# Order of VectorE's low parts and sums, and order of the last pair's down units, in a fused attention and two-mixer kernel

## The edit

`tail` now holds `a_low(0, 0)`, which stood in `head` in front of `t1_low(0)`. In a turning pair `h_low(n, 0)` comes behind `combine(n, 6)` and no longer ahead of it, and the next pair's `combine(n, 1)`, which overwrites part of `h`, waits for it. In a leaving pair `ahead_low(cc + 1, 4)` comes behind `combine(n, 6)`. The order `UNITS_LAST` of the down units (tiles in twos, both halves of two tiles before the next two) is kept for the last pair of the first three chunks; the very last pair of the kernel takes `UNITS`, all six tiles of the first half and then all six of the second.

```diff
             def down(n, unit):
                 cc = chunk_of[n]
                 leaves = n + 1 in pbase
-                e, k = (UNITS_LAST if leaves else UNITS)[unit]
+                e, k = (UNITS_LAST if leaving(n) else UNITS)[unit]
...
                 if q == 1:
                     dve.wait_ge(snap_done, woven(n) + 1)
+                    if turning(n - 1):
+                        dve.wait_ge(hs_made, 2 * woven(n) - 1)
...
             def head():
-                a_low(0, 0)
                 t1_low(0)

             def tail():
                 for t in range(GT):
                     add_mix(0, t)
+                a_low(0, 0)
...
                     combine(n, 5, c12, c12, 5)
-                    h_low(n, 0)
+                    if not turning(n):
+                        h_low(n, 0)
+                    combine(n, 6, c21, c21, 3)
+                    if turning(n):
+                        h_low(n, 0)
                     if leaving(n):
                         ahead_low(cc + 1, 4)
-                    combine(n, 6, c21, c21, 3)
-                    if leaving(n):
                         ahead_low(cc + 1, 5)
```

## The program it belongs to

```python
mask = q_assign[:, :, :, None] == k_assign[:, :, None, :]
attn = softmax(np.where(mask, scale * q @ k.T, -1e9));  x = attn @ v      # (2, 768, 512)
# mixer 1                                    # mixer 2
h = x.T @ U @ V                              # h = relu(x.T @ w_tok1) @ w_tok2
u = x + h.T                                  # u = x + h.T
y = u + relu(u @ w_ch1) @ w_ch2              # y = u + relu(u @ w_ch1) @ w_ch2
```

## Baseline

| | |
|---|---|
| median of three runs | 769.96 us (767.26 to 770.82) |
| profiled execution, its own time | 769.45 us |
| span of its profile | 767.6 us |
| PE busy | 750.3 us (98%) |
| DVE (VectorE) busy | 550.3 us (72%) |
| ACT (ScalarE) busy | 386.7 us (50%) |
| POOL (GpSimd) busy | 267.4 us (35%) |
| granted TensorE clock | 1.0 over the span |
| chain that ended last | PE 85%, DVE 7%, issue 3%, ACT 2%, DMA 2% |
| last six stores | 256.0 KB each, median 2.0 us from issue to landing |
| DMA in the busy slices of these stores | 353 to 397 GB/s |
| last `add_down` before the end | two in 1.37 us from 763.82 us |

### Its profile

One profiled execution on the slowest core, in us unless ns is written; L12 is line 12 of the kernel. 1 busy time (PEld: TensorE's weight loads), 2 busy tenths in 40 slices (PEclk: granted clock), 3 DMA queues, 4 the chain that ended last, 5 costly groups with the idle time before them and its releaser, 6 DMA issues.

```text
span 767.6 us, 12480 instructions
## 1 busy us (share of the span) xinstructions
PE 750.3 (98%) x4177; PEld 675.1 (88%) x4177; DVE 550.3 (72%) x865; ACT 386.7 (50%) x702; POOL 267.4 (35%) x278
## 2 busy tenths in 40 slices
PE   7989999999999999999999999999999999999997
PEld 6878999999999898988888888888888989889886
DVE  5788999999999777676577555545955555975554
ACT  5477888888888555343354222344440344423310
POOL 1351332233677522312565213244561244423000
PEclk9999999999999999999999999999999999999999
DMA  8926354444534013422111022111201111341002
GB/s 253 232 95 154 93 123 109 111 119 100 128 92 120 1 56 109 140 90 73 56 56 56 23 80 64 56 56 56 82 29 56 55 56 56 92 155 55 28 29 82
DMA packets 64043, 66.65 MB, mean 87 GB/s; under 512 B 6400, under 2 KB 53824, under 8 KB 64000
## 3 DMA queue, kind: packets, MB, share of 16 engines
q1 hardware_dynamic: 64000, 66.09, 30.6%
HBM read 42.27 MB, written 4.72 MB: 61 GB/s over the span
## 4 chain that ended last, share of the span: by engine, by line
PE 85%; DVE 7%; issue 3%; ACT 2%; DMA 2%; SPq 1%; POOL 0%; DVEq 0%; ACTq 0%
PE bank L1255 27%; PE bank L1233 22%; PE back L779 7%; PE front L675 4%; PE back L797 4%; PE back L799 4%; PE front L678 4%; PE bank L1174 2%; PE bank L1159 2%; PE bank L1205 2%; DVE h L1590 1%; PE bank L1185 1%; PE back L808 1%; SPq L286 1%; PE front L699 1%
## 5 line engine op out<-in xcount | busy, mean ns | idle before, releaser
L1395 ACT ACTIVATE qT_hi<-h 128x768 fp32r<-128x768 f32 x52 | 44.0, 846 | 227.9 <-DVE h L1590 173.4
L1255 PE MATMUL bank<-w_hi,kT_hi 128*128 128x512 f32 x336 | 133.2, 396 | 0.0
L1255 PE MATMUL bank<-w_lo,qT_hi 128*128 128x512 f32 x336 | 132.6, 395 | 0.0
L1255 PE MATMUL bank<-w_hi,qT_hi 128*128 128x512 f32 x336 | 131.6, 392 | 0.9 <-DVE kT_hi L1580 0.7
L1233 PE MATMUL bank<-bc_hi,a_hi 128*128 128x384 f32 x364 | 122.9, 338 | 1.9 <-DVE h L1590 1.9
L1233 PE MATMUL bank<-bc_lo,a_hi 128*128 128x384 f32 x364 | 122.5, 337 | 0.0
L1233 PE MATMUL bank<-bc_hi,a_lo 128*128 128x384 f32 x364 | 121.9, 335 | 0.0
L1580 DVE SCALAR_TENSOR_TENSOR kT_hi<-h,qT_hi 128x768 fp32r<-128x768 f32 x52 | 60.3, 1159 | 66.7 <-ACT qT_hi L1395 66.7
L1067 POOL TENSOR_TENSOR a_raw<-a_raw 128x256 f32<-128x256 f32 x26 | 23.9, 918 | 237.5 <-DMA a_raw<-in_moe_w_ch_dram 237.5
L1590 DVE TENSOR_TENSOR h<-bank,h 128x384 f32<-128x384 f32 x130 | 69.5, 551 | 45.6 <-PE bank L1233 45.5
L632 DVE TENSOR_TENSOR pT_lo<-back,pT_hi 128x384 fp32r<-128x384 f32 x192 | 97.8, 551 | 5.9 <-ACT pT_hi L531 3.0
(11 more groups left out here) (164 smaller groups left out, 1400.1 us busy)
## 6 DMA issues: line engine op xcount, KB each, us to landing
a_raw<-in_moe_w_ch_dram SPq DMA_DIRECT2D x56, 256.0 KB, 3.2
w_raw<-in_moe_w_ch_dram SPq DMA_DIRECT2D x56, 256.0 KB, 2.7
Q<-qT_hi SPq DMA_DIRECT2D x64, 96.0 KB, 2.2
K<-kT_hi SPq DMA_DIRECT2D x64, 96.0 KB, 2.2
q_raw<-in_q_dram SPq DMA_DIRECT2D x8, 384.0 KB, 6.1
k_raw<-in_k_dram SPq DMA_DIRECT2D x8, 384.0 KB, 7.3
Q<-qT_lo SPq DMA_DIRECT2D x32, 96.0 KB, 2.1
K<-kT_lo SPq DMA_DIRECT2D x32, 96.0 KB, 2.1
```

The source lines that it names most:

```text
L1255: last = nc.tensor.matmul(acc[k][:, :], y[hs_at(n)][:, e, k * P:(k + 1) * P], w[n % 2][:, e, :], start=(start and i == 0), stop=(stop and ...
L1395: nc.scalar.activation(hs_hi[0][:, e, :], h[:, e, :], ACT.Relu).then_inc(hs_hi_made, 1)
```

## Forecast, written ahead of the run

PE is busy for 98% of the span, so only its few waits can be won: 2.9 us (turning and leaving pairs) + 1.15 (head) + 0.85 (end) = 4.9 us. Forecast 765.2 us, range 763.5 to 767.8.

## On the chip

Run time went down by 0.67%.

| | before | after |
|---|---|---|
| median | 769.62 us (767.26 to 770.82, 7 runs) | 763.88 us (762.81 to 764.99, 7 runs) |
| ratio after to before | | 0.9933, 95% interval 0.9919 to 0.9947 |
| span of the profiled execution | 767.6 us | 761.7 us |

(The median of before is over more runs than the table ahead of the prediction has.) The kernel is faster by 0.67%, 5.7 us.

A forecast was written before the change was run, and what follows sets the result against it.

The forecast's parts named there:

- TensorE has nothing but these few waits to lose, and what is won stays won: Whole kernel: PE is busy 98% of the span, only few waits (4.0 us listed) can be won; nothing later swallows it.
- A wait costs the distance between the starts of two matmuls less the normal distance: PE's waits: in the turning pair, starts 0.74 us apart against about 0.17 make the cost 0.57 us, not 0.40.
- 2.9 us for the six sums: Three turning and three leaving pairs: waits for a `combine` vanish, 0.57 us per turning and some 0.4 per leaving pair.
- 0.85 us for the last pair: Kernel's end: PE needs the second `h_low` at the seventh unit instead of the third, gaining 0.85 us.
- In the turning pair `h_low` behind the sum still ends in time: Turning pairs: with the sum put ahead, `h_low` still ends about 0.7 us before its down unit.
- In the leaving pair 1.49 us of low part stand in front of the sum for nothing: Leaving pairs: 1.49 us of `ahead_low` no longer stands ahead of the sum; its own reader comes much later.
- The head wins nearly all of `a_low`'s 1.20 us, 1.15 us: Head: `t1_low` moves up by 1.20 us, `a_low` fits VectorE's idle time, and 1.15 us reaches the first group.
- The stores at the end may form a backlog of some tenths: Kernel's end: six 256 KB stores need about the 0.7 us between tiles, so a backlog of some tenths is possible.
- The way to no gain: Bunched stores queue at the end and slowed `h_low` becomes PE's new wait in turning pairs, ending at about 771 us.

## Looking back

### Why the prediction was right

Predicted were 765.2 us (763.5 to 767.8), measured 763.88. The main cause of the measured 5.7 us is that TensorE no longer pauses behind VectorE in seven places, and pauses 1.1 us less in an eighth. The seven are three turning pairs (in which the next chunk's input is transposed), three leaving pairs (the last of each of the first three chunks) and the kernel's last pair; the eighth is the start of the first layer's low-rank token mixing. The largest part is the order of the sums in the turning and leaving pairs: with that order alone the kernel took 766.15 us against 769.38, and its trace puts the gain of this edit at 3.2 us. With `a_low` moved behind the mix sums alone (767.97 us) it is 1.1 us by the trace, with the last pair's order alone (767.95 us) 1.0 us. Their sum, 5.3 us, is the 5.3 us that the trace of the whole change shows in the places of the edits.

- *TensorE has nothing but these few waits to lose, and what is won stays won.* Right. Between the places of the edits the lead of the changed kernel over the one before doesn't move, except for 0.26 us given back in the two places behind a leaving pair where the second layer's token mixing starts (`token_first`). TensorE needs there a low part that GpSimd makes (`stage_low`), before and after:

```profile
409.37 2.14 POOL L1077 TENSOR_TENSOR kT_hi<-x,qT_hi 128x512 fp32r<-128x512 f32 x1 [4.29 <-ACT qT_hi L1380]
```
```profile
406.93 2.15 POOL L1077 TENSOR_TENSOR kT_hi<-x,qT_hi 128x512 fp32r<-128x512 f32 x1 [4.29 <-ACT qT_hi L1380]
```

  Before, it ended at 411.51, 0.58 us ahead of the matmul that reads it (412.09). After, it ends at 409.08 and the matmul starts at 409.22, right behind it. GpSimd's part starts from a sum of VectorE (`add_down`), which came 2.44 us earlier than before, while TensorE was 2.94 us earlier. In both traces VectorE works without a break from the leaving pair's first `h_low` to that sum, so it keeps the lead with which it came, and the 0.47 us that TensorE wins in the leaving pair don't reach it. In the kernels that leave the leaving pairs as they were, nothing is given back there.
- *A wait costs the distance between the starts of two matmuls less the normal distance; 2.9 us for the six sums, 0.85 us for the last pair.* Right in mechanism, too small in size: this is the term that was mis-sized. They measured 3.46 us (0.68 and 0.47 us for a turning and a leaving pair) and 0.96 us. What was left out is the restart: the distance to the matmul after the next is longer than normal too. The rows of the kernel before show it at the three kinds of pause:

```profile
370.49 0.44 PE L1233 MATMUL bank<-bc_hi,a_hi 128*128 128x384 f32 x1 [0.40 <-DVE h L1590]
370.77 0.34 PE L1233 MATMUL bank<-bc_lo,a_hi 128*128 128x384 f32 x1
```
```profile
401.71 0.34 PE L1233 MATMUL bank<-bc_hi,a_lo 128*128 128x384 f32 x1
402.27 0.41 PE L1233 MATMUL bank<-bc_hi,a_hi 128*128 128x384 f32 x1 [0.22 <-DVE h L1590]
402.52 0.34 PE L1233 MATMUL bank<-bc_lo,a_hi 128*128 128x384 f32 x1
```
```profile
756.28 0.39 PE L1255 MATMUL bank<-w_hi,kT_hi 128*128 128x512 f32 x1
757.38 0.47 PE L1255 MATMUL bank<-w_hi,qT_hi 128*128 128x512 f32 x1 [0.71 <-DVE kT_hi L1580]
757.69 0.39 PE L1255 MATMUL bank<-w_lo,qT_hi 128*128 128x512 f32 x1
```

  The matmul behind a pause is followed after 0.28, 0.25 and 0.31 us, where 0.17 and 0.23 us are normal. In the turning pair 0.57 us of pause and 0.11 us of restart make the 0.68 us that were won; in the leaving pair 0.39 + 0.08 = 0.47; in the last pair 0.87 + 0.08 = 0.95. The profile's list of waits gives 0.40, 0.22 and 0.71 us for the same three, so it shows only 47 to 75% of what such a wait costs. What in the restart takes the time wasn't tested.
- *In the turning pair `h_low` behind the sum still ends in time.* Right: it ends at 368.19, 1.0 us before the down matmul that reads it (369.18). It runs long there too, 1.81 us, because GpSimd works beside it, but nobody waits for its end any more.
- *In the leaving pair 1.49 us of low part stand in front of the sum for nothing.* Right: behind the sum they delay nobody.
- *The head wins nearly all of `a_low`'s 1.20 us, 1.15 us.* Right: 1.11 us, and with that edit alone 1.09 us.
- *The stores at the end may form a backlog of some tenths.* It stayed under 0.1 us: from the start of the last matmul to the end it was 3.57 us before, 3.62 us after and 3.61 us with the last pair's order alone.
- *The way to no gain, a slowed `h_low` as TensorE's new wait and stores that queue up.* Neither happened, by the numbers above.

The sum was predicted as 4.9 us and came as 5.3 by the trace; the medians differ by 5.7, which is within the ratio's interval (4.1 to 6.2 us). The 0.57 us by which the two profiled executions differ ahead of the change is spread from run to run: in six profiled executions, of kernels that are the same up to there, the first low-rank matmul starts at 257.73, 257.16, 258.29, 256.88, 256.54 and 258.16 us.

What the cause of the turning pair's wait was, the prediction said only in half: it put the wait down to the order on VectorE. With the order left as it was and GpSimd's sums begun after `h_low`, the kernel took 766.71 us against 769.38 and the turning pairs' waits were gone as well, 2.1 us by the trace. Order and neighbour were both needed for the wait, and taking away either one ends it. The leaving pairs may be the same: the low part in front of the sum took 1.49 us beside GpSimd, and one of the same shape 4 us earlier, with GpSimd idle, 0.94 us. By an estimate from these rows the sum would come 0.55 us sooner, more than the 0.39 us of the pause. No run tested it.

### What to carry to other kernels

On an engine that works through a fixed order, put the instruction that frees another engine's buffer ahead of the one whose reader comes later; to find such places, look for the few listed waits of the bottleneck engine, however short, and price each from the distance of the starts, over the matmul behind the pause as well. Compare one and the same matmul in two traces to see where a lead is won or lost: with the median alone, edits of 1 us in 770 hardly stand out from a spread of 4.6 us between runs of the kernel before. When an instruction in such a place takes twice its usual time, look at what runs beside it before blaming the order.

### What the runs showed of the hardware

VectorE's `h_low` reads two tensors in SBUF, the on-chip memory, and takes 0.96 us by itself. Beside a GpSimd `tensor_tensor` the two hold each other up. The second `h_low` of the turning pair after the change, and GpSimd beside it:

```profile
368.24 2.48 DVE L1580 SCALAR_TENSOR_TENSOR kT_hi<-h,qT_hi 128x768 fp32r<-128x768 f32 x1
```
```profile
365.52 1.86 POOL L1085 TENSOR_TENSOR x_area<-uT 128x768 f32<-128x768 f32 x1 [0.18 <-ACT uT L1354]
367.45 2.45 POOL L1087 TENSOR_TENSOR x_area<-uT,x_area 128x768 f32<-128x768 f32 x1
369.86 2.57 POOL L1088 TENSOR_TENSOR uT<-uT 128x768 f32<-128x768 f32 x1
```

GpSimd's first two instructions end at 367.38 and 369.90, and the two `h_low` (366.38 for 1.81 us, then this one) end at 368.19 and 370.72, each 0.81 to 0.82 us behind. With GpSimd's sums moved later it is the same: GpSimd ends at 371.21, the `h_low` beside it at 372.03, 0.82 us behind. So `h_low` didn't run at half speed; by these times it stood still until GpSimd's instruction was done, and then needed 0.8 us. It goes the other way too. GpSimd's second and third instructions began while an `h_low` was under way, and end at 369.90 and 372.43, each 1.71 us behind the end of that `h_low`. In the kernel with GpSimd's sums moved later the third one has no `h_low` beside it and takes 1.85 us instead of 2.57:

```profile
373.69 1.85 POOL L1089 TENSOR_TENSOR uT<-uT 128x768 f32<-128x768 f32 x1
```

The `combine`, which reads one operand from PSUM, stays at 0.53 to 0.57 us in the kernel before, beside GpSimd or not. The Trainium skill, page "SBUF — State Buffer", section "Who interferes with whom", says that a VectorE instruction with two inputs in SBUF contends with a GpSimd instruction that reads SBUF. It calls what they share an exclusive lock, and says of VectorE's two-port modes that the one who issues first keeps it for the whole instruction while the other is blocked. These rows agree, and show the blocking, in both directions, for an instruction with two inputs in SBUF.

The other thing is the restart of the matmul stream, 0.08 to 0.11 us on top of each pause, at a granted clock of 1.0.
